# Attention and two routed expert layers: places from one rounded running sum, last copies in halves, the first x ahead of weights

### Which function is being tuned?

```python
def _attn_ref(q, k, v):                      # q, k, v: 2 x 8 x 1152 x 64
    q_pool = q.reshape(B, H, S // 2, 2, D).mean(axis=3)
    scores = scale * np.matmul(q_pool, k.transpose(0, 1, 3, 2))
    attn = softmax(scores)                   # sum + 1e-09
    return np.matmul(attn, v)

def _moe_ref(x, w_gate, w1, w2, capacity):   # x 1152 x 512, E 8, F 1024, capacity 288
    logits = x @ w_gate
    expert_idx = np.argmax(logits, axis=1)
    gate_w = probs[np.arange(N), expert_idx]
    # the first `capacity` tokens of each expert are kept, in token order
    h = np.maximum(np.einsum('ecd,edf->ecf', disp, w1), 0.0)
    y = np.einsum('ecf,efd->ecd', h, w2)
    # out[i] = gate_w[i] * y of the token, 0 for one not kept

def _moe2_ref(x, w_skip, w_gate, w1, w2):
    do_compute = x @ w_skip > 0              # about half of the tokens
    out = x.copy()
    # for those: expert e = argmax(xc @ w_gate), no capacity
    out[do_compute] = xc + gate_w * (np.maximum(xc @ w1[e], 0.0) @ w2[e])

def reference(**kwargs):
    x = attention, as 1152 x 512
    return _moe2_ref(x=_moe_ref(x=x, **moe_kwargs), **moe2_kwargs)
```

### Which lines change?

The places come from a running sum that starts from a large constant (`ROUND`), at which a float's spacing is one grain, so that adding rounds to whole grains. A small matmul adds a constant to the counts, to round up. The sum is one scan of 8 experts (`ends`) and replaces the comparison with grain steps, a masked sum for the starts and another for the ends. Places begin at 128, so that 0 means none. The last output copy of the attention and the last y's copy, transposes and transposed copy are made in halves, and the latter moves from ScalarE to VectorE. The logits' sums move ahead of the last output copy. SyncE waits for the first gathered x before it issues the second layer's matrix 0. `sum_gates` of the first routing moves ahead of the wait for the found rows. The last head's x is stored in the order in which its parts are written. `keep_busy` calls go from 18 and 19 to 14 each, and from 16 and 12 to 8 each.

```diff
--- before.py
+++ after.py
@@ -51,7 +51,7 @@
     SHIFT = PER_TILE.bit_length() - 1
     NGRAIN = (B * SQ - E) // GRAIN + E
     NSLOT = -(-NGRAIN // (2 * PER_TILE)) * 2
-    NCMP = B * SQ // GRAIN
+    ROUND = float(GRAIN * 3 << 22)
     KB = S // 3
     QC = B * (SQ + HALF)
     QMID = FULL * P
...
@@ -224,7 +219,7 @@
         y_turned, yt_ready, lg_done, lg_copied = (sem(n) for n in ("y_turned", "yt_ready", "lg_done", "lg_copied"))
         res_loaded = sem("res_loaded")
 
-        CONST_STEPS = 27
+        CONST_STEPS = 23
         START = 1
         FIRST, SECOND = 0, 1
         PIECE = DC * F // PARTS
@@ -455,14 +450,18 @@
             sp.wait_ge(kq_cut, H - 1)
             load_matrix(FIRST, 0, 2)
             store_x(H - 2)
-            store_x(H - 1)
+            last_rows = token_rows(x_dram[0])
+            for i, written in ((0, 2 * H - 1), (1, 2 * H - 1), (3, 2 * H - 1), (2, 2 * H)):
+                sp.wait_ge(x_written, written)
+                parts, tiles, rows = last_rows[i]
+                sp.dma_start(rows[:, :, (H - 1) * D:H * D], xpair[parts, tiles, :]).then_inc(x_stored, 16)
 
 
             attention_over(sp)
             sp.wait_ge(zeroed, NT * 16)
             sp.wait_ge(x_stored, 16 * 4 * H)
+            sp.wait_ge(x_loaded_[0], 16)
             load_matrix(SECOND, 0, 0)
-            sp.wait_ge(x_loaded_[0], 16)
             load_matrix(SECOND, 0, 1)
             load_matrix(FIRST, 0, 3)
             load_matrix(SECOND, 0, 2)
@@ -562,18 +561,13 @@
             link(nc.gpsimd.affine_select(out=scratch[:], in_=ones[:], pattern=[[1, P]], compare_op=ALU.is_ge,
                                          fill=0.0, base=-HALF, channel_multiplier=0))
             link(nc.gpsimd.tensor_copy(into_upper[:], scratch[:]))
-            for dst, pattern, base in ((expert_rank, [[-1, E]], E), (grain_steps, [[GRAIN, NCMP]], 0),
-                                       (iota_grain, [[1, NTAB]], 0), (iota_slot, [[1, NSLOT]], 0),
+            for dst, pattern, base in ((expert_rank, [[-1, E]], E), (iota_grain, [[GRAIN, NTAB]], P),
+                                       (iota_slot, [[1, NSLOT]], 1),
                                        (iota_p, [[1, P]], 0)):
                 link(nc.gpsimd.iota(dst[:], pattern, base=base, channel_multiplier=0,
                                     allow_small_or_imprecise_dtypes=True))
-            link(nc.gpsimd.memset(grain_steps[:, 0:1], -1.0))
-            link(nc.gpsimd.memset(upto[:], 1.0))
-            link(nc.gpsimd.affine_select(out=upto[:], in_=upto[:], pattern=[[1, E], [-1, E]], compare_op=ALU.is_ge,
-                                         fill=0.0, base=0, channel_multiplier=0))
-            link(nc.gpsimd.memset(earlier[:], float(GRAIN)))
-            link(nc.gpsimd.affine_select(out=earlier[:], in_=earlier[:], pattern=[[1, E], [-1, E]],
-                                         compare_op=ALU.is_gt, fill=0.0, base=0, channel_multiplier=0))
+            link(nc.gpsimd.memset(half_grain[:], (GRAIN - 1) / (2.0 * P)))
+            link(nc.gpsimd.memset(ends[:, 0:1], ROUND + P))
             for b in range(B):
                 link(nc.gpsimd.iota(token_id[:, b * (MID + 1):b * (MID + 1) + FULL], [[P, FULL]], base=b * SQ + 1,
                                     channel_multiplier=1, allow_small_or_imprecise_dtypes=True))
@@ -626,7 +620,10 @@
                     settle()
                     column(idx_y, rows_out[m], t)
                     pool.wait_ge(idx_ready, count)
-                    pool.wait_ge(y_copied, t + 1)
+                    if last:
+                        pool.wait_ge(ylast_copied, 2)
+                    else:
+                        pool.wait_ge(y_copied, t + 1)
                     settle()
                     src, dst = (ylast if last else ysb, x_dram[1]) if m == 0 else (orow, out)
                     nc.gpsimd.indirect_dma_start(
...
@@ -773,10 +770,15 @@
                     pe.wait_ge(mid_copied, h + 1)
                 else:
                     pe.wait_ge(x_written, h * 2 + 1)
-                pe.wait_ge(ot_copied, h * 2 + (b + 1))
+                if last:
+                    pe.wait_ge(ot_part, 1)
+                else:
+                    pe.wait_ge(ot_copied, h * 2 + (b + 1))
                 hs = head_index(h)
                 places = [OT[:, b, i * P:(i + 1) * P] for i in range(FULL)] + ([OTm[:]] if b == 0 else [])
                 for n, src in enumerate(places):
+                    if last and n == 2:
+                        pe.wait_ge(ot_copied, h * 2 + (b + 1))
                     mm = pe.matmul(bank(MISC)[:, n * C72:(n + 1) * C72], src,
                                    back[:, hs, :].rearrange("p o c -> p (o c)"), start=True, stop=True)
                 mm.then_inc(turned_back, 1)
...
@@ -869,6 +871,7 @@
                                      start=False, stop=False, skip_group_check=True)
 
                 pe.matmul(place_of(0, n), before[:], hot, start=True, stop=False, skip_group_check=True)
+                pe.matmul(place_of(n, n + 1), whole[:], half_grain[:].unsqueeze(1), start=False, stop=False, skip_group_check=True)
                 if m == 0:
                     for t in range(MID):
                         counted(whole, t, t + 1, n + 1)
@@ -881,7 +884,7 @@
                     for t in range(n):
                         mm = counted(whole, t, t + 1, n + 1)
                 mm.then_inc(pos_ready, 1)
-                keep_busy((18, 19)[m], HID_BANK + 1)
+                keep_busy((14, 14)[m], HID_BANK + 1)
 
                 pe.wait_ge(ids_ready, m + 1)
                 for t in range(n):
@@ -898,7 +901,7 @@
                     mm = pe.matmul(psum[:, 6, 0:2 * NSLOT].rearrange("p (a j) -> p a j", a=2), r_place[:, t, :],
                                    r_ids[:, 1:3, t, :], start=(t == 0), stop=(t == n - 1))
                 mm.then_inc(gates_found, 1)
-                keep_busy((16, 12)[m], HID_BANK + 1)
+                keep_busy((8, 8)[m], HID_BANK + 1)
 
                 x_loaded, x_turned, xt_ready = (x[m] for x in (x_loaded_, x_turned_, xt_ready_))
                 hidden_done, relu_ready, hid_turned, ht_ready = (
@@ -969,16 +972,19 @@
                         if c % 4 == 3:
                             mm.then_inc(hid_turned, 1)
 
-                def turn_y(t):
-                    pe.wait_ge(y_copied, t + 1)
+                def turn_y():
+
+                    for i in range(2):
+                        pe.wait_ge(ylast_copied, i + 1)
+                        for c in range(2 * i, 2 * i + 2):
+                            mm = pe.transpose(bank(YT_BANK + i)[:, c * P:(c + 1) * P], ylast[:, c * P:(c + 1) * P], ident[:])
+                        mm.then_inc(y_turned, 1)
+
+                def next_logits():
+
                     for c in range(DC):
-                        mm = pe.transpose(bank(YT_BANK)[:, c * P:(c + 1) * P], ylast[:, c * P:(c + 1) * P], ident[:])
-                    mm.then_inc(y_turned, 1)
-
-                def next_logits():
-
-                    pe.wait_ge(yt_ready, 1)
-                    for c in range(DC):
+                        if c % 2 == 0:
+                            pe.wait_ge(yt_ready, c // 2 + 1)
                         mm = pe.matmul(bank(LG_BANK, E + 1), yT[:, c * P:(c + 1) * P], wcat[:, c, :],
                                        start=(c == 0), stop=(c == DC - 1))
                     mm.then_inc(lg_done, 1)
...
@@ -1160,12 +1166,9 @@
                 copy_hidden(rest + 1)
                 if m == 0:
                     act.wait_ge(y_done_[0], rest + (2 + START))
-                    nc.scalar.copy(ylast[:], bank(Y_BANK)).then_inc(y_copied_[0], 1)
-                    act.wait_ge(y_turned, 1)
-                    nc.scalar.copy(yT[:], bank(YT_BANK)).then_inc(yt_ready, 1)
-                    act.wait_ge(lg_done, 1)
-                    nc.scalar.copy(logits2[:, bass.ds(rest + 1, 1), :].rearrange("p o c -> p (o c)"), bank(LG_BANK, E + 1)
-                                   ).then_inc(lg_copied, 1)
+                    for i in range(2):
+                        half = slice(i * 2 * P, (i + 1) * 2 * P)
+                        nc.scalar.copy(ylast[:, half], bank(Y_BANK)[:, half]).then_inc(ylast_copied, 1)
 
 
         @block.vector
@@ -1191,13 +1194,17 @@
                 for j in js:
                     copy_turned(h, turn_no(b, j))
 
-            def copy_output(b, h):
+            def copy_output(b, h, last=False):
 
                 u = h * 2 + b
                 dve.wait_ge(pv_done, u * 2 + 2)
                 if not isinstance(u, int) or u >= 2:
                     dve.wait_ge(turned_back, u - 1)
-                nc.vector.tensor_copy(OT[:, b, :], bank(PV_BANK)).then_inc(ot_copied, 1)
+                if last:
+                    nc.vector.tensor_copy(OT[:, b, 0:2 * P], bank(PV_BANK, 2 * P)).then_inc(ot_part, 1)
+                    nc.vector.tensor_copy(OT[:, b, 2 * P:4 * P], bank(PV_BANK)[:, 2 * P:4 * P]).then_inc(ot_copied, 1)
```

(101 more changed lines are left out.)

### What does the profiler show before the change?

The page is one execution under the profiler, slowest core; times in us unless marked ns, Lnnn a source line. Parts: engine busy times, 40 slices in busy tenths (PEclk is TensorE's granted clock), DMA queues, the critical chain, the costliest instruction groups (busy, mean ns, idle before and its releaser), DMA issues.

```text
span 616.9 us, 12447 instructions
## 1 busy us (share of the span) xinstructions
PE 594.9 (96%) x3719; PEld 352.3 (57%) x3720; DVE 315.1 (51%) x666; ACT 266.9 (43%) x439; POOL 191.5 (31%) x168
## 2 busy tenths in 40 slices
PE   8899999999999999998999999999999999999993
PEld 7677787877777777777333333333395333333331
DVE  5457565657575756656355652965574220322220
ACT  4655565655565656520244444444102444444410
POOL 4785635344453800001012221122211122222222
PEclk9999999999999999999999999999999999999997
DMA  8979818171721062006999397780846798841111
GB/s 201 291 184 258 186 39 173 39 166 45 153 50 26 11 232 87 22 9 208 399 391 409 124 352 275 284 307 29 305 174 229 274 312 322 321 150 43 45 52 61
DMA packets 42637, 111.61 MB, mean 181 GB/s; under 512 B 16020, under 2 KB 16020, under 8 KB 41536
## 3 DMA queue, kind: packets, MB, share of 16 engines
q1 hardware_dynamic: 38528, 99.03, 50.5%
q0 software_dynamic: 4080, 12.22, 5.7%
HBM read 102.68 MB, written 12.06 MB: 186 GB/s over the span
## 4 chain that ended last, share of the span: by engine, by line
PE 90%; DMA 2%; DVE 2%; issue 2%; ACT 2%; POOLq 0%; POOL 0%; SPq 0%; DVEq 0%; ACTq 0%
PE psum L929 41%; PE psum L704 14%; PE psum L718 11%; PE psum L752 9%; PE psum L916 4%; PE psum L838 3%; PE psum L780 3%; PE psum L764 1%; PE psum L748 1%; DMA xraw<-moe_in,rows_in 1%; DVE probs L1181 1%; ACT probs L1019 1%; PE psum L931 1%; DMA qraw<-in_q_dram 1%; DMA res<-moe_in,idx_r 1%
## 5 line engine op out<-in xcount | busy, mean ns | idle before, releaser
L929 PE MATMUL psum<-w1ring,XT 128*64 x304 | 134.5, 595 | 0.8 <-ACT XT L1126 0.4
L929 PE MATMUL psum<-w2ring,HT 128*64 x304 | 133.7, 592 | 1.7 <-DVE wright L323 1.7
L931 PE MATMUL psum<-wright,XT 128*64 128x512 f32 x304 | 134.5, 595 | 0.0
L931 PE MATMUL psum<-wright,HT 128*64 128x512 f32 x304 | 133.7, 592 | 0.0
L1181 DVE TENSOR_SCALAR_CACHE_REDUCE probs<-psum 128x1152 f32<-128x1152 f32 x72 | 97.5, 1357 | 62.6 <-PE psum L704 62.6
L1019 ACT ACTIVATE probs<-probs,nmax 128x1152 f32<-128x1152 f32 x72 | 90.7, 1260 | 45.6 <-DVE probs L1181 45.6
L704 PE MATMUL psum<-KT,QT 128*128 128x384 f32 x480 | 102.0, 350 | 3.0 <-DVE probs L1181 1.7
L929 PEld LDWEIGHTS psum<-w2ring,HT 128*64 128x64 f32 x304 | 41.5, 137 | 87.3 <-issue 87.3
L704 PEld LDWEIGHTS psum<-KT,QT 128*128 128x128 f32 x480 | 80.2, 188 | 15.0 <-issue 7.9
L929 PEld LDWEIGHTS psum<-w1ring,XT 128*64 128x64 f32 x304 | 40.1, 137 | 79.8 <-issue 79.8
L718 PE MATMUL psum<-ident,probs 128*128 128x128 f32 x648 | 82.0, 275 | 1.1 <-ACT probs L1019 0.6
(11 more groups left out here) (169 smaller groups left out, 645.7 us busy)
## 6 DMA issues: line engine op xcount, KB each, us to landing
w1ring<-in_moe_w_dram SPq DMA_DIRECT2D x64, 512.0 KB, 6.9
w2ring<-in_moe_w_dram SPq DMA_DIRECT2D x64, 512.0 KB, 7.1
qraw<-in_q_dram SPq DMA_DIRECT2D x30, 288.0 KB, 10.0
kraw<-in_k_dram SPq DMA_DIRECT2D x14, 576.0 KB, 9.2
V<-in_v_dram SPq DMA_DIRECT2D x8, 576.0 KB, 4.0
moe_in<-zero SPq DMA_DIRECT2D x9, 256.0 KB, 3.1
wnext<-in_next_w_dram SPq DMA_DIRECT2D x1, 2304.0 KB, 17.1
out_dram<-moe_in SPq DMA_DIRECT2D x1, 2304.0 KB, 9.4
```

The lines of the kernel that those rows point to most:

```text
L929: pe.matmul(psum[0:GRAIN, b, :], lhs[:, c * P:c * P + GRAIN], left, start=first, stop=last, skip_group_check=True)
L931: return pe.matmul(psum[GRAIN:P, b, :], lhs[:, c * P + GRAIN:(c + 1) * P], wright[k][:, cols], start=first, stop=last, skip_group_check=True)
```

### How long did it take before?

| | before |
|---|---|
| median of 3 runs | 618.69 us (618.34 to 618.90) |
| the profiled execution's own time | 618.62 us |
| its span | 616.9 us |
| TensorE busy | 594.9 us (96%) |
| VectorE busy | 315.1 us (51%) |
| ScalarE busy | 266.9 us (43%) |
| GpSimd busy | 191.5 us (31%) |
| mean granted TensorE clock | 0.995 |
| share of TensorE in the chain that ended last | 90% |

### What happened to the run time?

Run time stayed within half a per cent, down by 0.49%.

The kernel after took 615.46 us (median of 5 runs, 615.38 to 616.15) against 618.69 us before (5 runs, 618.34 to 618.90): 3.2 us less, ratio 0.9951 with a 95% interval of 0.9940 to 0.9962. The span went from 616.9 to 613.6 us.

A forecast was written before the change was run, and what follows sets the result against it. The prediction took TensorE, busy for 96% of the span, to bound the kernel, with the change acting at its two seams: 3.1 us from the first and 1.6 us from the second, so 618.7 - 4.7 = 614.0 us, range 612.0 to 616.2.

The forecast's parts named there:

- 3.1 us from the first: First routing: row table 1.2 us earlier, gather of the first x 1.9 us less; sum 3.1 us.
- 1.6 us from the second: Second routing: faster last y and places, gather starting 1.7 us earlier, perhaps 0.2 us longer beside the output copy; sum 1.6 us.
- The places: Both routings: chain from positions to rounded places falls from 2.3 to 1.4 us; nine steps become six in the first.
- The first x ahead of the second-layer weights: First routing: the gather, 6.28 us while second-layer weights loaded, takes 4.4 us as in the second routing: 1.9 us less.
- the 1.2 us forecast for the found rows: First routing: fill ahead of the row search ends near 279.3 instead of 280.5, so the row table comes 1.2 us earlier.
- this fall of the clock: Both seams: thinner fill lets TensorE's clock fall; with waits from shifted weights over 6 us given back, 620.5 us; slower 0.03.
- the forecast's term for the last y: Second routing: halved copies of the last y, its transpose and a shorter way to the one-hot give about 0.5 us.
- 0.7 us earlier had been forecast: Second routing, ahead of the one-hot: about 0.5 us from the last y's tail and 0.2 us from dropping one mask step.
- The delayed second-layer weights: First expert stage: 2 MB land near 292, needed near 302; later loads run some 1.5 us later, which slack takes.
- The attention's halves: First routing: last attention output copied in halves, logit sums moved ahead into idle time; logits some 0.35 us earlier.

### Why was the prediction right, and which term was wrong?

The forecast was 4.7 us less, 614.0 us; measured were 3.2 us less, 615.46 us. The way and the range held. The forecast was a sum of two seams, the routings ahead of the two expert stages: 3.1 us from the first and 1.6 us from the second. The first gave 3.6 us, the second nothing, and 0.35 us were lost at the end. That the total stayed in the range is in part luck, as the surplus of the first seam covered some of what the second lacked.

The main cause of the gain is the first seam, where TensorE starts the first expert layer 3.6 us earlier. The forecast had 3.1 us. Two delays shrank: the found rows are written 1.06 us earlier, and the gather of the first x takes 2.6 us less. Three parts of the change act there together:

- The places: the rounded running sum needs fewer steps on VectorE. The forecast had the chain at 1.4 us instead of 2.3; in the second seam, where it is the same chain, it took 1.33 us. With the change's order of weights, its halves and engines of the last copies and its cut of fill behind the gates all undone, so that little but the new places and the cut of fill ahead of the row search was left, the seams were 0.9 and 1.4 us shorter than before, and the kernel took 616.65 us. The forecast had this term right.
- The first x ahead of the second-layer weights: the forecast took 1.9 us off the gather, measured to the first transpose were 2.6 us (6.33 to 3.77 us). It had taken the second routing's gather of 4.4 us as the model for one without weights beside it, and so gave 0.7 us too little; of the 1.2 us forecast for the found rows 1.06 came. Put alone into the kernel before, the order brought 1.3 us (617.25 us): the x had landed 0.9 us before TensorE ended its fill.
- The fill: it brings time only because the other parts make it superfluous. The kernel after with the old fill took 619.04 us (618.16 to 618.50 us in the runs whose clock stayed up), so without the cut next to nothing is left of the gain. In the kernel before, less fill alone made it 623.04 us: TensorE idled 3.10 us for the first x, the granted clock fell to 0.71 and 0.51 of full in stretches of 5 us, a mix of the levels 2.4 and 1.2 GHz, and groups of matmuls took up to 1.8 times as long (3.15 us instead of 1.73). With the change whole but the weights first the kernel took 619.07 us. The forecast had named this fall of the clock as the way to a slower kernel; it is real, and it is the early gather, which leaves 0.88 us of idle time, that keeps it away here.

The step that failed is the forecast's term for the last y: that the halved copies, the transpose and a shorter way to the one-hot give 0.5 us. The time from the end of the last y product to the last logits grew by 1.0 us (3.27 to 4.28), and 0.56 us more lie between the logits' copy and the first step of the routing (0.20 to 0.76). The cause is not the halving. The change moved the copy of the transposed y and that of its logits from ScalarE, which had been idle for 7.00 us, to VectorE, whose queue still held 2.3 us of loop steps for tiles that don't exist. The transposes began at 443.41 us and VectorE's copy at 445.42 us. Behind the logits it also had a register load that it used to make while waiting. With the two copies back on ScalarE, in halves, the kernel took 613.24 us, and with the old whole copies on ScalarE 613.36 us: so the move costs about 2.2 us, and the halves of y give little, 0.3 us of the seam in one profiled execution of each and nothing that the times show. With the register load alone taken out the kernel took 614.47 us. The second seam was 20.04 us before and 20.03 after: the first matmul on the one-hot came 1.5 us later in it, where 0.7 us earlier had been forecast, and that took up the 1.5 us that the places and the cut of fill gave behind it. The trace of the kernel before doesn't show these loop steps by themselves: VectorE's row there has one wait of 3.21 us for ScalarE's logits, and by the program's order the loop steps and the register load lie in it. So the forecast had counted as free an engine whose waiting time was not all waiting.

"TensorE: Matmul & The Clock Gate", Architectural detail, in the Trainium skill has VectorE's queue as strictly first in, first out; the trace agrees, as the copy of the transposed y stood 2.25 us behind loop steps that have nothing to do with it.

The delayed second-layer weights cost nothing, as forecast: the y copies of the first tiles keep their distance to the first hidden product (23.73 us after, 23.72 before). The attention's halves, forecast at 0.35 us, are worth at most 0.3 us (613.67 us without any halves against 613.36 us with the attention's alone, measured in different series). When they alone were taken from the kernel after it took 616.42 us, 0.96 more, but three of its six runs had a lower granted clock. The rest of the difference, 0.35 us, lies in the last gather of residual rows, which took 4.05 us instead of 3.70; no part of the change touches it, and near kernels show 3.64 to 4.42 us for it, so it is no effect of the change that these runs can show.

The move to VectorE has a second price, which the profiled execution of the kernel after doesn't show. The wait for the transposed y leaves TensorE idle for 1.34 us, and in some executions the clock falls behind it: with the old fill put back, the runs whose clock stayed up took 618.16 to 618.50 us and the others 619.04 to 619.68. In the one of the latter that was traced (619.47 us) the clock did fall behind this wait (22 passes of fill took 4.33 us instead of 2.70); that it was there in the others, too, is inferred.

The fastest version is the kernel after with the two y copies on ScalarE and 12 calls of fill ahead of each row search: 612.88 us, 6.1 us under the 618.94 us of the kernel before beside it.

### What carries over to other kernels?

Before work moves to another engine, look at what that engine's queue still holds at that moment, its loop steps and register loads too: an engine that looks idle by its busy time may still be some microseconds of its own queue away, here 2.3. Halving a copy to overlap it is worth little beside putting it on the engine that is really free. And cuts of fill, the matmuls whose result nothing reads, go with the cut of the wait that the fill covered: alone they let TensorE's clock fall, and a shorter wait without them hides behind the fill.

### What did the runs show of the hardware?

- The same 1.34 us of idle TensorE, ahead of the last logits, left the granted clock at full in four profiled executions (22 passes of fill behind it took 2.70 us) and brought it down in two (4.30 and 4.33 us, granted clock 0.75 and 0.89 in the 5 us from 445 to 450 us). Behind 3.10 and 3.26 us, ahead of the first x, it fell in both.
- A gather of 128 rows of 2 KB took 6.33 us to its use beside a 2 MB stream of weights and 3.77 us without it.
- Four passes of a loop whose body isn't taken cost VectorE's queue about 2.3 us.
